# A hashed-attention and two-layer MoE kernel: ScalarE's next exponential and TensorE's next scores put between the two halves of a tile's transposed probabilities

## The chip, the cores and the metric

The kernel runs on one core of a Trainium2 chip. The metric is the device time of one execution in microseconds (us), the median of several runs. Five engines work side by side, each through its own list of instructions in the order in which the program writes them: TensorE (PE; its weight loads are listed as PEld), VectorE (DVE), ScalarE (ACT), GpSimd (POOL) and SyncE (SP), which issues most DMAs. They meet at semaphores: an instruction that waits holds all that stand behind it on its engine.

## The reference

```python
def _attn_ref(q, k, v, proj):                   # (2, 8, 768, 64) each; proj (64, 6)
    ...
    mask = q_bucket[:, :, :, None] == k_bucket[:, :, None, :]   # signs of q @ proj, k @ proj
    scores = scale * np.matmul(q, k.transpose(0, 1, 3, 2))
    scores = np.where(mask, scores, -1000000000.0)
    scores = scores - np.max(scores, axis=-1, keepdims=True)
    attn = np.exp(scores)
    attn = attn / (np.sum(attn, axis=-1, keepdims=True) + 1e-09)
    return np.matmul(attn, v).astype(np.float32)

def reference(**kwargs):
    ...
    attn_out = _attn_ref(**attn_kwargs)
    x = np.ascontiguousarray(attn_out.transpose(0, 2, 1, 3)).reshape(B * S, H * D)
    x = _moe_ref(x=x, **moe_kwargs)      # silu(x @ w_gate) * (x @ w_val) @ w_out
    return _moe2_ref(x=x, **moe2_kwargs) # leaky(x @ w_in) @ w_out
```

## The kernel before

All matrix products run on operands that are split into a rounded high part and a low part (the rest), so that a product takes two or three matmuls. The attention comes first (to about 280 us), the two MoE layers follow; the change touches the attention alone.

The attention works on 96 **tiles**: tile g holds 128 rows of the scores of one head against all 768 keys. Six tiles make a head, twelve a pair of heads (`STEPS = 12`); below, a **slot** is a tile's number within its pair, 0 to 11. Each engine's part of tile g:

- TensorE `scores(g)` (L953, L956): four matmuls into two of four score banks of PSUM. They run two tiles ahead: `scores(g+2)` stands in the loop at tile g.
- VectorE `row_max(g)` (L687) reduces the scores, and `row_bias(g)` (L695) makes the bias and scale of the exponential from the maximum. Both also run two tiles ahead.
- ScalarE `exps(g)` (L535) writes the probabilities `prob`, 128 x 768, with the row sums.
- TensorE transposes `prob` in two halves of three 128 x 128 blocks (L902), each into a bank of a **ring** of three PSUM banks (`RING = 3`).
- ScalarE `read_unit(("P", g, hf))` (L509) rounds a transposed half into `pt_hi`; VectorE `prob_lo(g, hf)` (L680) writes the rest, PSUM minus `pt_hi`, into `pt_lo`. The low part is the last reader of the bank: `lo_ok` frees it.
- TensorE `values(n, third)` (L977) multiplies a group of three finished tiles with v, a third of it (four matmuls) in each of the three tiles that follow. When the third third is done, ScalarE's `move_part` (L548) copies half of the result to `o_part`, VectorE's `x_sum` (L726) adds the other half, and only then may the next group's first third begin (`osum_ok`). `x_sum` stands in VectorE's loop at slots 0, 3, 6 and 9, ahead of the low parts.

Eight **extra units** per pair share the ring with the halves: at slots 0 and 1 the transposes of the next pair's k (read by ScalarE, L520), at 4 and 6 the hash projections `b` (six matmuls, L925 to L933; read by VectorE as `bits`, L715), at 3 and 7 the last pair's inverse row sums `R` (read by VectorE as `xf`, L737), at 9 and 10 the transposes of q of the pair after next (read by ScalarE, L515). TensorE issues a tile's unit after that tile's `values`; VectorE reads it at the start of the next tile, ahead of `x_sum` and the low parts. A unit may be written when what the ring held three units earlier has been read (`open_unit`). GpSimd splits q, k, v and the results into high and low parts (L402, L405).

The order is written out by hand in the program of each engine:

```python
# TensorE, tile g            # ScalarE, tile g            # VectorE, tile g
transposes of (g, 0), (g, 1) read_unit(("P", g, 0))       reader of extras(g - 1); x_sum
scores(g + 2)                read_unit(("P", g, 1))       prob_lo(g, 0); prob_lo(g, 1)
values(...)                  exps(g + 1)                  row_max(g + 2)
extras(g)                    reads q, k; move_part        row_bias(g + 2)
```

Of the kernel before, what the change touches and what calls it, by code (L numbers as in the profile page):

```python
# [10 lines left out]
P = 128  # L11
# [17 lines left out]
TILES = HEADS * NT  # L29
# [20 lines left out]
def extras(g):  # L50

    p, s = divmod(g, STEPS)
    if s not in EXTRAS:
        return []
    kind, hf, ahead = EXTRAS[s]
    return [(kind, p + ahead, hf)] if 0 <= p + ahead < PAIRS else []
# [20 lines left out]
def moe_attention_kernel(nc, q, k, v, proj, w_gate, w_val, w_out, w2_in, w2_out, alpha, out):  # L77
# [9 lines left out]
    with ctx:  # L87
        def sb(name, shape, dt=fp32, stack=ctx):
            return stack.enter_context(nc.sbuf_tensor(name, shape, dt))
# [38 lines left out]
        prob = sb("prob", [P, 2, S], stack=att)  # L128
# [89 lines left out]
        def bank(unit):  # L218
            return RING0 + UNIT_AT[unit] % RING

        def head_rows(hd):

            return slice(hd % 2 * D, hd % 2 * D + D)
# [4 lines left out]
        def half(hf):  # L228
            return slice(hf * HALF, hf * HALF + HALF)

        def t_cols(t):
            return slice(t * P, t * P + P)
# [268 lines left out]
        def _(act):  # L501
            def read_unit(unit):

                act.wait_ge(ring_full, UNIT_AT[unit] + 1)
                u = psum[:, bank(unit), 0:HALF]
                kind, at, hf = unit
                if kind == "P":
                    t = at % GROUP
                    nc.scalar.activation(pt_hi[:, at // GROUP % 2, 3 * hf:3 * hf + 3, t_cols(t)],  # L509
                                         u.rearrange("p (k n) -> p k n", k=3), ACT.Copy).then_inc(hi_ok, 1)  # L510
                elif kind == "q":
                    if at > 1:

                        act.wait_ge(q_split, at - 1)
                    nc.scalar.activation(tq[:, half(hf)], u, ACT.Copy).then_inc(tq_ok, 1)  # L515
                else:
                    if at > 1:

                        act.wait_ge(k_split, at - 1)
                    nc.scalar.activation(tk[:, half(hf)], u, ACT.Copy, scale=SCALE).then_inc(tk_ok, 1)  # L520
# [9 lines left out]
            def exps(g):  # L530
                u, s0 = g % 12, SCORE_BANKS[g % 2]
                p, s = divmod(g, STEPS)

                act.wait_ge(bias_ok, g + 1)
                nc.scalar.activation(prob[:, g % 2, :].rearrange("p (h n) -> p h n", h=2),  # L535
                                     psum[:, s0:s0 + 2, 0:HALF], ACT.Exp,
                                     bias=rbias[:, u, 0:1], scale=rbias[:, u, 1:2],
                                     accum_out=rsum[:, p % 2, s // NT, s % NT:s % NT + 1]).then_inc(exp_ok, 1)

            def move_part(n):  # L540

                hd = n // NG

                act.wait_ge(av_ok, n + 1)
                if n >= 2:

                    act.wait_ge(osum_ok, n - 1)
                nc.scalar.activation(o_part[head_rows(hd), n % 2, :], psum[other_rows(hd), OUT_BANK, 0:HALF],  # L548
                                     ACT.Copy).then_inc(part_ok, 1)
# [24 lines left out]
            exps(0)  # L574
            for g in range(TILES):
                read_unit(("P", g, 0))
                read_unit(("P", g, 1))
                if g + 1 < TILES:
                    exps(g + 1)
                for unit in extras(g):  # L580
                    if unit[0] in ("q", "k"):
                        read_unit(unit)
                if g % GROUP == GROUP - 1 and g >= 2 * GROUP - 1:
                    move_part(g // GROUP - 1)
# [85 lines left out]
        def _(dve):  # L670
# [4 lines left out]
            def prob_lo(g, hf):  # L675

                dve.wait_ge(hi_ok, 2 * g + hf + 1)
                u = psum[:, bank(("P", g, hf)), 0:HALF]
                part = (slice(None), g // GROUP % 2, slice(3 * hf, 3 * hf + 3), t_cols(g % GROUP))
                nc.vector.tensor_tensor(pt_lo[part], u.rearrange("p (k n) -> p k n", k=3),  # L680
                                        pt_hi[part].bitcast(fp32), ALU.subtract).then_inc(lo_ok, 1)
# [17 lines left out]
            def row_sums(p):  # L699

                dve.wait_ge(exp_ok, STEPS * p + STEPS)
                nc.vector.tensor_scalar(rinv[:, p % 2], rsum[:, p % 2], 1e-9, None, ALU.add).then_inc(inv_step, 1)

            def row_inverse(p):
                dve.wait_ge(inv_step, p + 1)
                nc.vector.reciprocal(rinv[:, p % 2], rinv[:, p % 2]).then_inc(inv_ok, 1)
# [11 lines left out]
            def x_sum(n):  # L718
                hd, hf = divmod(n, NG)
                rows = head_rows(hd)  # L720
                if hd > 1:

                    dve.wait_ge(xf_ok, 2 * (hd // 2 - 1) + hf + 1)

                dve.wait_ge(part_ok, n + 1)
                nc.vector.tensor_tensor(o_sum[rows, hf, :], psum[rows, OUT_BANK, 0:HALF], o_part[rows, n % 2, :],  # L726
                                        ALU.add).then_inc(osum_ok, 1)
# [60 lines left out]
            for g in range(TILES):  # L788
                if g > 0:
                    for unit in extras(g - 1):  # L790
                        other_unit(unit)
                if g % GROUP == 0 and g >= 2 * GROUP:
                    x_sum(g // GROUP - 2)
                prob_lo(g, 0)
                prob_lo(g, 1)
                if g + 2 < TILES:
                    row_max(g + 2)
                if g % STEPS == 0 and g > 0:
                    row_sums(g // STEPS - 1)
                if g + 2 < TILES:  # L800
                    row_bias(g + 2)
                if g % STEPS == 0 and g > 0:
                    row_inverse(g // STEPS - 1)
            row_sums(PAIRS - 1)
            x_sum(GROUPS - 2)
            row_inverse(PAIRS - 1)
# [75 lines left out]
        def _(pe):  # L882
            def open_unit(unit):
                idx = UNIT_AT[unit]
                if idx >= RING:

                    kind, at, hf = UNITS[idx - RING]
                    if kind == "P":
                        pe.wait_ge(lo_ok, 2 * at + hf + 1)
                    elif kind == "q":  # L890
                        pe.wait_ge(tq_ok, 2 * at - 1 + hf)
                    elif kind == "k":
                        pe.wait_ge(tk_ok, 2 * at - 1 + hf)
                    elif kind == "b":
                        pe.wait_ge(bits_ok, 2 * at + hf + 1)
                    else:
                        pe.wait_ge(xf_ok, 2 * at + hf + 1)
                return psum[:, bank(unit), :]

            def transposes(u, tiles):  # L900
                for n, tile in enumerate(tiles):
                    ins = nc.tensor.transpose(u[:, n * P:n * P + P], tile, ident[:, :])  # L902
                ins.then_inc(ring_full, 1)

            def turned(unit):

# [36 lines left out]
            def scores(g):  # L943
                hd, t = divmod(g, NT)
                slot, s0 = hd % SLOTS, SCORE_BANKS[g % 2]
                if t == 0:

                    pe.wait_ge(head_in[slot], HEAD_IN * (hd // SLOTS + 1))
                if g >= 2:

                    pe.wait_ge(exp_ok, g - 1)
                for hf in range(2):
                    nc.tensor.matmul(psum[:, s0 + hf, 0:HALF], qa[:, slot, t_cols(t)], ka[:, slot, half(hf)],  # L953
                                     start=True, stop=False)
                for hf in range(2):
                    ins = nc.tensor.matmul(psum[:, s0 + hf, 0:HALF], qb[0:76, slot, t_cols(t)],  # L956
                                           kb[0:76, slot, half(hf)], start=False, stop=True)
                ins.then_inc(scored, 1)
# [45 lines left out]
            for g in range(TILES):  # L1004

                pe.wait_ge(exp_ok, g + 1)
                for hf in range(2):
                    u = open_unit(("P", g, hf))
                    transposes(u, [prob[:, g % 2, t_cols(n)] for n in range(3 * hf, 3 * hf + 3)])
                if g + 2 < TILES:  # L1010
                    scores(g + 2)
                if g >= GROUP:
                    values(g // GROUP - 1, g % GROUP)
                for unit in extras(g):
                    other_unit(unit)
# [149 lines left out]
```

## Time and profile before

| | us |
|---|---|
| median of 3 runs (855.63 to 856.56) | 855.71 |
| the profiled execution's own time | 856.38 |
| its span, first to last instruction | 854.6 |
| attention, first to last exponential start (tiles 0 to 95) | 23.10 to 273.48 |
| PE busy over the span | 822.7 (96%) |
| DVE / ACT / POOL busy over the span | 527.5 / 386.6 / 311.6 |

A row of the timeline is: start in us from the span's start, duration in us, engine, line, operation, what it writes and reads, how many instructions are merged in the row, and in brackets how long the engine was idle before it and which instruction ended that. A row "x2" gives the time from the first one's start to the last one's end. Engines are pipelined: the next instruction can start a little before the last has ended. `PEclk` is the granted TensorE clock as a share of full speed.

### The profile page before, as it was taken

The page shows a single profiled execution, that of the slowest core. Times are in us where ns is not written, and L with a number is a line of the kernel's source. Part 1 is how long each engine was busy: PE and PEld are TensorE (multiplying, and loading weights), DVE is VectorE, ACT ScalarE, POOL GpSimd, SP SyncE. Part 2 cuts the span into 40 slices and gives each one's busy share as a digit, 9 for nine tenths or more (in the row PEclk, how much of TensorE's full clock was granted, in tenths as well). Part 3 has the DMA queues.
Part 4 walks back from the last instruction along what each step waited for, and adds up shares of the span by engine and source line. Part 5 has one row for each costly group of instructions (what it writes and reads, how often), then busy time and mean ns, then how long its engine had stood idle before and what let it go on. Part 6 is the DMA issues. An engine that isn't in the chain of part 4 may idle for free.

```text
span 854.6 us, 13061 instructions
## 1 busy us (share of the span) xinstructions
PE 822.7 (96%) x4656; PEld 768.9 (90%) x4656; DVE 527.5 (62%) x766; ACT 386.6 (45%) x673; POOL 311.6 (36%) x188
## 2 busy tenths in 40 slices
PE   4899999999998999999999999999999999999998
PEld 3788889889887999999988989999999999899896
DVE  2889999999998578780044434347878303443433
ACT  2687887887887343432222222234344222222222
POOL 3323433432411445454432323234545533232231
PEclk8799999999999999999999999999999999999999
DMA  9935635635520021212122122142121222221212
GB/s 212 204 83 126 148 82 119 148 84 116 112 57 1 25 71 52 68 37 74 56 75 74 52 71 68 42 148 74 49 74 37 62 61 74 74 65 57 74 37 75
DMA packets 99667, 68.76 MB, mean 80 GB/s; under 512 B 31921, under 2 KB 87729, under 8 KB 99633
## 3 DMA queue, kind: packets, MB, share of 16 engines
q1 hardware_dynamic: 97824, 67.34, 29.9%
q10 hardware_dynamic: 1808, 0.98, 0.5%
q8 instruction: 20, 0.33, 0.2%
q14 instruction: 15, 0.11, 0.0%
HBM read 45.10 MB, written 3.15 MB: 56 GB/s over the span
## 4 chain that ended last, share of the span: by engine, by line
PE 85%; ACT 9%; DVE 3%; DMA 1%; issue 1%; SPq 0%
PE psum L1024 22%; PE psum L1026 22%; PE psum L1025 22%; PE psum L902 8%; PE psum L977 5%; ACT prob L535 4%; ACT pt_hi L509 4%; PE psum L953 2%; PE psum L956 2%; DVE negmax L687 1%; DVE pt_lo L680 1%; DMA kb<-bits 1%; DMA raw_k<-k 1%; DVE o_sum L726 0%; PE psum L925 0%
## 5 line engine op out<-in xcount | busy, mean ns | idle before, releaser
L458 POOL TENSOR_TENSOR w_lo<-w_raw,w_hi 128x1024 fp32r<-128x1024 f32 x74 | 177.4, 2398 | 270.1 <-ACT w_hi L559 270.1
L1024 PE MATMUL psum<-x_hi,w_hi 128*128 128x384 f32 x640 | 214.7, 335 | 1.7 <-DVE gf L850 1.7
L1026 PE MATMUL psum<-x_hi,w_lo 128*128 128x384 f32 x640 | 214.2, 335 | 0.0
L1025 PE MATMUL psum<-x_lo,w_hi 128*128 128x384 f32 x640 | 214.0, 334 | 0.0
L559 ACT ACTIVATE w_hi<-w_raw 128x1024 fp32r<-128x1024 f32 x74 | 78.4, 1060 | 173.2 <-PE psum L1026 173.1
L821 DVE RECIPROCAL expg<-expg 128x768 f32<-128x768 f32 x24 | 118.9, 4953 | 40.0 <-ACT expg L599 40.0
L1024 PEld LDWEIGHTS psum<-x_hi,w_hi 128*128 128x128 f32 x640 | 120.1, 188 | 4.4 <-issue 2.3
L1025 PEld LDWEIGHTS psum<-x_lo,w_hi 128*128 128x128 f32 x640 | 120.2, 188 | 1.3
L1026 PEld LDWEIGHTS psum<-x_hi,w_lo 128*128 128x128 f32 x640 | 120.1, 188 | 0.0
L680 DVE TENSOR_TENSOR pt_lo<-psum,pt_hi 128x384 fp32r<-128x384 f32 x192 | 98.0, 552 | 16.6 <-ACT pt_hi L509 15.5
L848 DVE TENSOR_SCALAR neg<-psum,alpha_c 128x384 f32<-128x384 f32 x64 | 39.3, 614 | 103.6 <-PE psum L1026 103.6
L509 ACT ACTIVATE pt_hi<-psum 128x384 fp32r<-128x384 f32 x192 | 83.9, 488 | 41.1 <-PE psum L902 36.8
L535 ACT ACTIVATE prob<-psum,rbias 128x768 f32<-128x768 f32 x96 | 95.8, 998 | 5.5 <-DVE rbias L695 5.5
L687 DVE TENSOR_REDUCE negmax<-psum 128x1 f32<-128x768 f32 x96 | 91.0, 948 | 8.0 <-PE psum L956 7.9
L902 PE MATMUL psum<-ident,prob 128*128 128x128 f32 x576 | 83.7, 282 | 11.1 <-ACT prob L535 11.0
L622 ACT ACTIVATE g_hi<-gf 128x384 fp32r<-128x384 f32 x64 | 33.6, 525 | 131.1 <-DVE gf L850 131.1
L902 PEld LDWEIGHTS psum<-ident,prob 128*128 128x128 f32 x576 | 63.9, 142 | 28.6 <-ACT prob L535 26.0
L1026 PE MATMUL psum<-w_hi,g_lo 128*128 128x512 f32 x192 | 75.7, 394 | 0.0
L1024 PE MATMUL psum<-w_hi,g_hi 128*128 128x512 f32 x192 | 75.6, 394 | 0.0
L1025 PE MATMUL psum<-w_lo,g_hi 128*128 128x512 f32 x192 | 75.6, 394 | 0.0
L482 POOL TENSOR_TENSOR s_lo<-sf,s_hi 128x768 f32 x24 | 44.2, 1842 | 75.8 <-ACT s_hi L605 75.8
L977 PE MATMUL psum<-pt_hi,vs 128*128 128x384 f32 x192 | 66.4, 346 | 3.3 <-DVE o_sum L726 2.5
(93 smaller groups left out, 1230.9 us busy)
## 6 DMA issues: line engine op xcount, KB each, us to landing
w_raw<-moe_w_in SPq DMA_DIRECT2D x30, 256.0 KB, 2.8
w_raw<-moe_w_out SPq DMA_DIRECT2D x30, 256.0 KB, 2.9
w_raw<-moe_w_gate SPq DMA_DIRECT2D x24, 256.0 KB, 3.0
w_raw<-moe_w_val SPq DMA_DIRECT2D x24, 256.0 KB, 3.3
w_raw<-moe_w_out SPq DMA_DIRECT2D x32, 192.0 KB, 2.6
ka<-tk_hi SPq DMA_DIRECT2D x30, 192.0 KB
raw_k<-k SPq DMA_DIRECT2D x16, 192.0 KB, 3.3
raw_v<-v SPq DMA_DIRECT2D x8, 384.0 KB, 3.4
```

Of the source, the lines that this page charges most:

```text
L458: nc.gpsimd.tensor_tensor(w_lo[:, slot, :], w_raw[:, slot, :], w_hi[:, slot, :].bitcast(fp32), ALU.subtract).then_inc(wlo_ok, 1)
L509: nc.scalar.activation(pt_hi[:, at // GROUP % 2, 3 * hf:3 * hf + 3, t_cols(t)], u.rearrange("p (k n) -> p k n", k=3), ACT.Copy).then_inc(h ...
L535: nc.scalar.activation(prob[:, g % 2, :].rearrange("p (h n) -> p h n", h=2), psum[:, s0:s0 + 2, 0:HALF], ACT.Exp, bias=rbias[:, u, 0:1], s ...
L559: nc.scalar.activation(w_hi[:, slot, :], w_raw[:, slot, :], ACT.Copy).then_inc(whi_ok, 1)
L680: nc.vector.tensor_tensor(pt_lo[part], u.rearrange("p (k n) -> p k n", k=3), pt_hi[part].bitcast(fp32), ALU.subtract).then_inc(lo_ok, 1)
L687: nc.vector.tensor_reduce(negmax[:, u, 0:1], psum[:, s0:s0 + 2, 0:HALF], AX.XY, ALU.max, negate=True).then_inc(max_ok, 1)
L821: nc.vector.reciprocal(expg[:, s], expg[:, s]).then_inc(silu_step, 1)
L902: ins = nc.tensor.transpose(u[:, n * P:n * P + P], tile, ident[:, :])
L977: ins = nc.tensor.matmul(psum[:, OUT_BANK, 0:HALF], vs[:, hd // 2 % 2, hd % 2, kt, :], part[:, n % 2, kt, :], start=kt == 0 and part is pt_hi,
L1024: nc.tensor.matmul(dst, ah, bh, start=first and n == 0, stop=False)
L1025: nc.tensor.matmul(dst, ah, bl, start=False, stop=False)
L1026: ins = nc.tensor.matmul(dst, al, bh, start=False, stop=last and n == len(pairs) - 1)
```

## The change

The work is the same; the order within a tile is another on three engines. On TensorE `scores(g+2)` moves between the two halves' transposes. On ScalarE `exps(g+1)` moves between the two halves' roundings. On VectorE the low part of a tile's second half moves to the next tile, behind that tile's extra unit and `x_sum`. The ring's list of units is as it was.

```diff
@@ ScalarE
             for g in range(TILES):
                 read_unit(("P", g, 0))
-                read_unit(("P", g, 1))
                 if g + 1 < TILES:
                     exps(g + 1)
+                read_unit(("P", g, 1))
                 for unit in extras(g):
@@ VectorE
                 if g % GROUP == 0 and g >= 2 * GROUP:
                     x_sum(g // GROUP - 2)
+                if g > 0:
+                    prob_lo(g - 1, 1)
                 prob_lo(g, 0)
-                prob_lo(g, 1)
                 if g + 2 < TILES:
                     row_max(g + 2)
...
+            prob_lo(TILES - 1, 1)
             row_sums(PAIRS - 1)
@@ TensorE
+            def turned_probs(g, hf):
+                u = open_unit(("P", g, hf))
+                transposes(u, [prob[:, g % 2, t_cols(n)] for n in range(3 * hf, 3 * hf + 3)])
...
                 pe.wait_ge(exp_ok, g + 1)
-                for hf in range(2):
-                    u = open_unit(("P", g, hf))
-                    transposes(u, [prob[:, g % 2, t_cols(n)] for n in range(3 * hf, 3 * hf + 3)])
+                turned_probs(g, 0)
                 if g + 2 < TILES:
                     scores(g + 2)
+                turned_probs(g, 1)
                 if g >= GROUP:
                     values(g // GROUP - 1, g % GROUP)
```

Two places of the order, with the semaphores that an instruction waits for. TensorE after a projection unit (slot 4 into slot 5, the first row is the unit's last matmul). Before:

```order
L933 MATMUL psum<-tk_hi,pr_lo 128x384
L902 MATMUL psum<-ident,prob 128x128 [waits lo_ok,exp_ok]
L902 MATMUL psum<-ident,prob 128x128 x2
L902 MATMUL psum<-ident,prob 128x128 [waits lo_ok]
L902 MATMUL psum<-ident,prob 128x128 x2
L953 MATMUL psum<-ka,qa 128x384 [waits exp_ok]
L953 MATMUL psum<-ka,qa 128x384
L956 MATMUL psum<-kb,qb 128x384 x2
L977 MATMUL psum<-pt_hi,vs 128x384 [waits lo_ok]
```

and in the change:

```order
L939 MATMUL psum<-tk_hi,pr_lo 128x384
L904 MATMUL psum<-ident,prob 128x128 [waits lo_ok,exp_ok]
L904 MATMUL psum<-ident,prob 128x128 x2
L959 MATMUL psum<-ka,qa 128x384 [waits exp_ok]
L959 MATMUL psum<-ka,qa 128x384
L962 MATMUL psum<-kb,qb 128x384 x2
L904 MATMUL psum<-ident,prob 128x128 [waits lo_ok]
L904 MATMUL psum<-ident,prob 128x128 x2
L983 MATMUL psum<-pt_hi,vs 128x384 [waits lo_ok]
```

The second half's transposes, with their wait for a low part, stand now behind the scores and right ahead of the values. ScalarE around a `move_part` (the copy to `o_part`), before:

```order
L535 ACTIVATE prob,rsum<-psum,rbias 128x768 [waits bias_ok]
L548 ACTIVATE o_part<-psum 64x384 [waits osum_ok,av_ok]
L509 ACTIVATE pt_hi<-psum 128x3x128 [waits ring_full] x2
L535 ACTIVATE prob,rsum<-psum,rbias 128x768 [waits bias_ok]
L509 ACTIVATE pt_hi<-psum 128x3x128 [waits ring_full] x2
```

and in the change:

```order
L535 ACTIVATE prob,rsum<-psum,rbias 128x768 [waits bias_ok]
L509 ACTIVATE pt_hi<-psum 128x3x128 [waits ring_full]
L548 ACTIVATE o_part<-psum 64x384 [waits osum_ok,av_ok]
L509 ACTIVATE pt_hi<-psum 128x3x128 [waits ring_full]
L535 ACTIVATE prob,rsum<-psum,rbias 128x768 [waits bias_ok]
```

The exponential stands now between the roundings of the two halves, and one rounding stands between an exponential and the copy to `o_part`.

## Rows read from the trace of the kernel before

**Rows 1.** Stretches: busy us (x instructions) of PE, PEld, DVE, ACT, POOL; clock; DMA.
```profile
100.00:200.00 100.00, 96.45 (x624) 87.69 (x622) 92.57 (x185) 80.75 (x176) 37.22 (x36) 1.00 0.55 122
```

**Rows 2.** Timeline of ScalarE, tiles 68 and 69 (slots 8 and 9).
```profile
204.61 1.00 ACT L535 ACTIVATE prob<-psum,rbias 128x768 f32<-128x768 f32 x1
206.33 0.87 ACT L509 ACTIVATE pt_hi<-psum 128x384 fp32r<-128x384 f32 x2 [0.64 <-PE psum L902]
207.09 1.00 ACT L535 ACTIVATE prob<-psum,rbias 128x768 f32<-128x768 f32 x1
208.20 0.49 ACT L548 ACTIVATE o_part<-psum 64x384 f32<-64x384 f32 x1
```

**Rows 3.** Timeline of TensorE: a projection unit, then tile 66; the wait at tile 69.
```profile
196.69 0.34 PE L925 MATMUL psum<-tq_hi,pr_hi 128*128 128x384 f32 x1
...
197.74 0.82 PE L902 MATMUL psum<-ident,prob 128*128 128x128 f32 x6
198.31 0.60 PE L953 MATMUL psum<-ka,qa 128*128 128x384 f32 x2
...
199.09 0.34 PE L977 MATMUL psum<-pt_hi,vs 128*128 128x384 f32 x1
...
208.23 0.87 PE L902 MATMUL psum<-ident,prob 128*128 128x128 f32 x6 [0.21 <-ACT prob L535]
208.86 0.59 PE L953 MATMUL psum<-ka,qa 128*128 128x384 f32 x2
```

**Rows 4.** Timeline of VectorE, tiles 68 and 69.
```profile
206.41 0.56 DVE L737 TENSOR_TENSOR xf<-psum,o_sum 128x384 f32<-128x384 f32 x1
206.88 1.01 DVE L680 TENSOR_TENSOR pt_lo<-psum,pt_hi 128x384 fp32r<-128x384 f32 x2
207.81 0.95 DVE L687 TENSOR_REDUCE negmax<-psum 128x1 f32<-128x768 f32 x1
208.79 0.16 DVE L695 SCALAR_TENSOR_TENSOR rbias<-negmax 128x2 f32<-128x2 f32 x1
208.87 0.55 DVE L726 TENSOR_TENSOR o_sum<-psum,o_part 64x384 f32<-64x384 f32 x1
209.34 0.55 DVE L680 TENSOR_TENSOR pt_lo<-psum,pt_hi 128x384 fp32r<-128x384 f32 x1
```

**Rows 5.** Timeline of VectorE after the projection unit of rows 3.
```profile
197.94 0.68 DVE L715 TENSOR_SCALAR bits<-psum,thr,gain 128x384 fp32r<-128x384 f32 x1
198.79 1.02 DVE L680 TENSOR_TENSOR pt_lo<-psum,pt_hi 128x384 fp32r<-128x384 f32 x2 [0.17 <-ACT pt_hi L509]
...
200.79 0.55 DVE L726 TENSOR_TENSOR o_sum<-psum,o_part 64x384 f32<-64x384 f32 x1
```

**Rows 6.** Timeline of all engines, from the read of k at slot 1 to slot 3.
```profile
189.46 0.49 ACT L520 ACTIVATE tk<-psum 128x384 f32<-128x384 f32 x1 [0.16 <-PE psum L902]
...
190.94 1.83 POOL L405 TENSOR_TENSOR tk_lo<-tk,tk_hi 128x768 fp32r<-128x768 f32 x1
...
192.38 0.41 DVE L695 SCALAR_TENSOR_TENSOR rbias<-negmax 128x2 f32<-128x2 f32 x1
...
192.82 0.56 DVE L726 TENSOR_TENSOR o_sum<-psum,o_part 64x384 f32<-64x384 f32 x1
...
193.41 0.56 DVE L680 TENSOR_TENSOR pt_lo<-psum,pt_hi 128x384 fp32r<-128x384 f32 x1
...
193.53 0.41 PE L977 MATMUL psum<-pt_hi,vs 128*128 128x384 f32 x1
```

**Rows 7.** Timeline of VectorE, slots 0 to 3 of the next pair.
```profile
216.72 0.56 DVE L726 TENSOR_TENSOR o_sum<-psum,o_part 64x384 f32<-64x384 f32 x1
...
219.24 0.16 DVE L695 SCALAR_TENSOR_TENSOR rbias<-negmax 128x2 f32<-128x2 f32 x1
...
219.64 1.02 DVE L680 TENSOR_TENSOR pt_lo<-psum,pt_hi 128x384 fp32r<-128x384 f32 x2
...
224.47 0.56 DVE L726 TENSOR_TENSOR o_sum<-psum,o_part 64x384 f32<-64x384 f32 x1
```

## The prediction, as it was written before the changed kernel ran

> **What bounds the kernel now.** I read the stretches first: between 100 and 200 us PE is busy 96.45, DVE 92.57 and ACT 80.75 of 100 us, at full clock [rows 1]. No engine is free enough to say which one sets the pace, so the next view is the timeline. A tile's exponential starts at 204.61, the next at 207.09: 2.48 us [rows 2]. Between them stands a loop over two engines: the transposes start 1.14 after an exponential's start (207.09 to 208.23) [rows 2, 3], the first rounding 1.72 after it, the second 0.38 later (the pair takes 0.87, one 0.49), the exponential 0.38 after that [rows 2]. TensorE stood idle before the transposes, ACT before the rounding. So in tiles without an extra unit this loop is the bound, not an engine's load. VectorE needs less: two low parts and the maximum's start 0.93, maximum to bias 0.98, bias to the next 0.08, together 2.0 [rows 4].
>
> From one `x_sum` to the next, three tiles apart, the trace has 7.97 (192.82 to 200.79), 8.08 (to 208.87), 7.85 (to 216.72) and 7.75 (to 224.47): 31.65 us per pair [rows 4 to 7].
>
> **What the change removes.** The second rounding leaves the loop: exponential, transposes, first rounding, next exponential is 1.72 + 0.38 = 2.10. That is 0.38 less per tile, where nothing else waits. Moving instructions within an engine adds no work; no DMA is touched, and SP's waits follow the loads and splits as before. TensorE's own work is 12 times 2.05 (six transposes 0.57, scores 0.78, four values at a projection's 1.05/6 each) [rows 3], plus six transposing units at half of 0.57 or a little more (0.33, with what the next in line gives back) and two projections at 1.05: 28.7 per pair. VectorE's is 12 times 2.0 and, for four `x_sum`, two `xf`, two `bits` and the row sums, some 4.5: 28.5. So 31.65 could fall to 28.7 at most.
>
> **What it adds.** Three waits, all through the low part of a second half, which VectorE now writes one tile later, behind the unit's reader and `x_sum`.
>
> 1. The ring. After a unit, the second half of tile g+1 takes the bank that the second half of tile g had. TensorE must hold these transposes until that low part is done, and the values and the next unit stand behind them. Before, it had long been written.
> 2. `move_part` is one rounding (0.38) later than 1.11 after the exponential (207.09 to 208.20) [rows 2], and it must be done before the next group's values and, through `x_sum`, before the low parts, the maximum and the bias of the tile after next.
> 3. The bias. It now ends shortly before the exponential that needs it. Rows 6 show what delays it: a bias began at 192.38 and took 0.41 instead of 0.16; it ended at 192.79, GpSimd's split that began at 190.94 for 1.83 at 192.77. From the read of k to the `x_sum` behind that bias, 3.36 (189.46 to 192.82), the chain runs through GpSimd.
>
> The times follow from a chain through one pair; each link is a wait or an order in the program, so the pair cannot be shorter than the chain. The links:
>
> - `x_sum` to low part 0.59 in the second head of a pair [rows 6], 0.47 in the first; two low parts 0.93; maximum 0.98; bias 0.08 [rows 4], with the row sums 0.40 [rows 7]; `xf` to low part 0.47 [rows 4].
> - Low part to the transposes that wait for it: not in the trace. A low part lasts 0.55 [rows 4]; bounds are 0.55 and 0.71, which `x_sum` to the values takes [rows 6]. I take 0.65, nearer to the transposes' own rows than to the values': 0.55, 0.06 since six transposes take 0.63 from a stand and 0.57 in flow [rows 3], and 0.04 of hand-over, an estimate between nothing and the 0.16 that `x_sum` leaves (0.71 - 0.55).
> - Those transposes 0.33, values 0.70, a projection to `bits` 1.25 (196.69 to 197.94) [rows 3, 5]; `bits` to the low part 0.60, an estimate: 0.68 less the 0.08 by which `xf` is overlapped; bounds 0.47 and the 0.85 of rows 5, where the low part waited for ScalarE.
> - A transposing unit to its reader 0.52: 1.72 - 1.14 less the 0.06 [rows 2, 3]. Values to `o_part` 0.90: three matmuls at 0.175, and 0.37 as behind the projection's last. `o_part` to `x_sum` 0.67 (208.20 to 208.87) [rows 2, 4]; `x_sum` to values 0.71 [rows 6], these values 0.76 from a stand.
>
> The four legs, `x_sum` to `x_sum`:
>
> - Slot 3 to 6 (units R and b): 0.59 + 0.93 + 0.98 + 0.08 + 0.47 (R's `xf`) + 0.65 + 0.33 + 0.70 + 1.25 (b) + 0.60 + 0.65 + 0.33 + 0.90 + 0.67 = 9.13, against 7.97: **+1.16**.
> - Slot 6 to 9 (b and R): 0.71 + 0.76 + 1.25 + 0.60 + 0.65 + 0.33 + 0.70 + 0.52 + 0.47 + 0.65 + 0.33 + 0.90 + 0.67 = 8.54, against 8.08: **+0.46**.
> - Slot 9 to 0 (q twice): 0.47 + 0.93 + 0.98 + 0.08 + 0.65 + 0.33 + 0.70 + 0.52 + 3.36 = 8.02, against 7.85: **+0.17**.
> - Slot 0 to 3 (k twice): 0.59 + 0.93 + 0.98 + 0.40 + 0.65 + 0.33 + 0.70 + 0.52 + 3.36 = 8.46, against 7.75 (216.72 to 224.47) [rows 7]: **+0.71**.
>
> Together 34.15, +2.50 per pair. Each leg occurs six times among the eight pairs (the first pair has no R and no `x_sum` before slot 6, the last no k, q or b): +15.0. What is left, some 20 tiles of the first pair, the seventh's end and the last pair, has few units; a group of three without any would take 0.47 + 0.93 + 0.98 + 0.21 (bias to exponential, 0.16 and a hand-over) + 2.10 + 1.49 (1.11 and a rounding) + 0.67 = 6.85 against three times 2.48, 0.6 less, but R and b cost there what they cost above. I take -1.5 for all of it, between -5 and +1. The MoE layers do not change. The profiled execution (856.38, span 854.6) becomes 869.9; it stands 0.67 above the median, so the median becomes 855.71 + 13.5 = **869.2 us**.
>
> One rule of the Trainium skill speaks on the first wait. TensorE: Matmul & The Clock Gate, Step-by-step: what each phase is for, says that TensorE can pull a weight load ahead of matmuls in flight. In the new wait only the bank is missing, not the probabilities, so by that rule the 0.06 of a start from a stand would fall away: 36 waits (six per pair, six pairs) times 0.06, 2.2 us less, 867.0. No row here shows a wait for a bank alone; the sum above keeps rows 3.
>
> **The rivals.**
>
> - *The low parts come in time, and the short loop shows.* Then the pair goes toward the 28.7 of TensorE's own work; at half that gain, 1.5 for each of eight pairs, the time is 844; at all of it 832. For it: the loop of 2.48 is plain in rows 2 and really cut. Against it: after a projection TensorE has 0.33 + 0.70 of transposes and scores to do before it needs the bank, while `bits`, the low part and the hand-over take 0.20 + 0.60 + 0.65 = 1.45. It would need `bits` to be read 0.4 sooner. Chance 0.12.
> - *Gain and loss cancel.* With `bits` to low part at 0.47, the hand-over at 0.55 and no wait for GpSimd (0.38 + 0.53 + 0.47 + 0.98 + 0.08 = 2.44 in place of 3.36 in two legs, 0.53 being a rounding and its hand-over), the chain is 31.5 long: 855.7. Chance 0.05.
> - *GpSimd stops the bias more often.* The two splits of v follow those of k at once, and those of `xf` follow each R; a bias caught at the start of one loses up to 1.83 - 0.16 = 1.7 [rows 6]. One more such catch of 1.0 in two legs of six pairs gives 12 more: 881. It decides where a bias starts inside a split and its exponential is already due. The Trainium skill, SBUF — State Buffer, Who interferes with whom, has this as a lock: a VectorE instruction with two SBUF inputs and a GpSimd one that reads SBUF exclude each other, and the first to start keeps the port. Chance 0.08.
>
> **How the numbers follow.** The forecast has 0.75; its own range, with the 36 hand-overs at 0.55 to 0.71 (-3.6 to +2.2), twelve `bits` at 0.47 to 0.85 (-1.6 to +3.0), the ends at -5 to +1 taken together, is 861 to 877. For 8 in 10 I reach down to the cancelling case, 857, and up toward the third rival, 878. A measurement of this kernel can tell about 0.2% (1.7 us) from no change. Slower by more: 0.75 + 0.08 = 0.83; within: 0.05; faster: 0.12.
>
> **What the profile would show.** If right: `x_sum` starts about 34 us apart per pair, with the longest leg from slot 3 to 6; TensorE idle ahead of the second half's transposes in tiles behind a unit, released by VectorE's `pt_lo`, about 0.4 behind a projection; ACT's exponential waiting for `rbias`; exponentials 2.1 to 2.3 apart only where no unit and no `x_sum` stands; PE's share between 100 and 200 us below 92%. It would be wrong if these transposes never wait for `pt_lo`, if the legs with b are no longer than before, or if the time went outside the attention.

## The result, and the profile after

The changed kernel takes 866.77 us (median of 4 runs, 866.38 to 868.07), the kernel before 855.67 beside it: ratio 1.0132, 95% interval 1.0120 to 1.0145. It is slower by 11.1 us; the forecast was slower by 13.5, 869.2 in a range of 857 to 878.

The profiled execution took 866.5 with a span of 864.7, 10.1 more than before. All of it is in the attention. The first exponential starts at 22.49 instead of 23.10 and the last at 283.70 instead of 273.48; from there to the end of the span it is 581.0 us against 581.1. Between 100 and 200 us:

```profile
100.00:200.00 100.00, 92.24 (x589) 81.64 (x588) 89.01 (x173) 77.21 (x166) 33.90 (x32) 1.00 0.49 110
```

Every engine does less per us than in [rows 1], at the same full clock: PE 92.24 instead of 96.45, DVE 89.01 instead of 92.57. No work was added: over the whole span PE's busy time grew by 1.3 us, DVE's by 4.5 and ACT's by 4.1, where the execution grew by 10.1 (DVE's share holds the longer biases shown below). So it is waits that lengthen the work. The profile page's shares by engine of the chain that ended last (followed back from the last instruction to what released it) say whose, first before, then after:

```profile
PE 85%; ACT 9%; DVE 3%; DMA 1%; issue 1%; SPq 0%
```

```profile
PE 77%; DVE 14%; ACT 3%; SPq 3%; issue 2%; DMA 1%; POOL 0%; DVEq 0%; POOLq 0%
```

ScalarE leaves the chain (9 to 3%): the loop of 2.48 is no longer the bound. VectorE enters it (3 to 14%). The waits of after between 100 and 200 us name its instructions (columns: us in total, times, the longest):

```profile
PEld psum L904 <- DVE pt_lo L680: 10.4, 18, 1.0
PE psum L904 <- DVE pt_lo L680: 4.2, 12, 0.7
PE psum L983 <- DVE o_sum L726: 3.7, 6, 0.6
...
DVE o_sum L726 <- ACT o_part L548: 2.5, 6, 0.4
```

In the same stretch of before, TensorE waited for no `pt_lo`, VectorE not for `o_part`, and for `o_sum` there is only this:

```profile
PE psum L977 <- DVE o_sum L726: 0.5, 3, 0.2
```

One **leg** (the stretch from one `x_sum` to the next, three tiles) shows all of it, slot 3 to slot 6 of a pair. Timeline of VectorE after:

```profile
200.77 0.56 DVE L726 TENSOR_TENSOR o_sum<-psum,o_part 64x384 f32<-64x384 f32 x1
201.37 1.02 DVE L680 TENSOR_TENSOR pt_lo<-psum,pt_hi 128x384 fp32r<-128x384 f32 x2
202.31 0.95 DVE L687 TENSOR_REDUCE negmax<-psum 128x1 f32<-128x768 f32 x1
203.29 0.17 DVE L695 SCALAR_TENSOR_TENSOR rbias<-negmax 128x2 f32<-128x2 f32 x1
203.39 0.56 DVE L737 TENSOR_TENSOR xf<-psum,o_sum 128x384 f32<-128x384 f32 x1
203.87 1.01 DVE L680 TENSOR_TENSOR pt_lo<-psum,pt_hi 128x384 fp32r<-128x384 f32 x2
...
206.81 0.68 DVE L715 TENSOR_SCALAR bits<-psum,thr,gain 128x384 fp32r<-128x384 f32 x1 [0.88 <-PE psum L939]
207.41 1.01 DVE L680 TENSOR_TENSOR pt_lo<-psum,pt_hi 128x384 fp32r<-128x384 f32 x2
...
209.88 0.55 DVE L726 TENSOR_TENSOR o_sum<-psum,o_part 64x384 f32<-64x384 f32 x1 [0.40 <-ACT o_part L548]
```

and of TensorE in the same stretch:

```profile
202.58 0.49 PE L904 MATMUL psum<-ident,prob 128*128 128x128 f32 x3
202.82 0.59 PE L959 MATMUL psum<-ka,qa 128*128 128x384 f32 x2
...
204.47 0.55 PE L904 MATMUL psum<-ident,prob 128*128 128x128 f32 x3 [0.70 <-DVE pt_lo L680]
204.77 0.42 PE L983 MATMUL psum<-pt_hi,vs 128*128 128x384 f32 x1
...
205.56 0.34 PE L931 MATMUL psum<-tq_hi,pr_hi 128*128 128x384 f32 x1
...
206.61 0.49 PE L904 MATMUL psum<-ident,prob 128*128 128x128 f32 x3
...
208.01 0.55 PE L904 MATMUL psum<-ident,prob 128*128 128x128 f32 x3 [0.21 <-DVE pt_lo L680]
208.31 0.42 PE L983 MATMUL psum<-pt_hi,vs 128*128 128x384 f32 x1
```

Read them as one zigzag. The low part that begins at 203.87 frees the bank, and 0.60 later the transposes of the second half start after 0.70 of idling. The values and the projection `b` stand behind them, so VectorE gets its `bits` only at 206.81, after 0.88 of idling; the low part behind `bits` frees the next bank, and the transposes that need it start at 208.01. The wait has turned into a loop between VectorE and TensorE that the kernel before did not have. ScalarE closes it:

```profile
203.49 0.99 ACT L535 ACTIVATE prob<-psum,rbias 128x768 f32<-128x768 f32 x1
...
207.14 0.49 ACT L509 ACTIVATE pt_hi<-psum 128x384 fp32r<-128x384 f32 x1 [1.59 <-PE psum L904]
207.53 0.99 ACT L535 ACTIVATE prob<-psum,rbias 128x768 f32<-128x768 f32 x1
...
208.59 0.49 ACT L509 ACTIVATE pt_hi<-psum 128x384 fp32r<-128x384 f32 x1
...
209.29 0.49 ACT L548 ACTIVATE o_part<-psum 64x384 f32<-64x384 f32 x1 [0.20 <-PE psum L983]
```

The exponential follows a single rounding after 0.39, as the change wants; but its tile began 4.04 after the one before it (203.49 to 207.53), where a tile with the same unit took 3.11 before:

```profile
195.91 1.00 ACT L535 ACTIVATE prob<-psum,rbias 128x768 f32<-128x768 f32 x1
...
199.02 1.00 ACT L535 ACTIVATE prob<-psum,rbias 128x768 f32<-128x768 f32 x1
```

The second new cost is at the end of the legs that pass through the reads of q and k. VectorE, then GpSimd:

```profile
199.75 0.99 DVE L695 SCALAR_TENSOR_TENSOR rbias<-negmax 128x2 f32<-128x2 f32 x1
```

```profile
198.88 1.84 POOL L405 TENSOR_TENSOR tk_lo<-tk,tk_hi 128x768 fp32r<-128x768 f32 x1
```

The bias ends at 200.74, GpSimd's split at 200.72; the `x_sum` at 200.77 stands behind it. The bias before [rows 6] was caught in the same way for 0.41. Fifteen of the 96 biases last over 0.25 us in both kernels (called **stopped** below), but their excess over 0.16, added up row by row, is 12.0 us after and 5.5 before.

### The profile page after: what moved, and what is told of

Read it like the earlier page. It is cut to its first block, busy times and chain, and to the rows that moved or that the text cites. A ratio compares the mean times of both kernels' runs of the same rounds, so it can differ in the third digit from the quotient of the medians.

```text
span 864.7 us, 13061 instructions
## 1 busy us (share of the span) xinstructions
PE 824.0 (95%) x4656; PEld 765.3 (89%) x4656; DVE 532.0 (62%) x766; ACT 390.7 (45%) x673; POOL 312.1 (36%) x188
## 4 chain that ended last, share of the span: by engine, by line
PE 77%; DVE 14%; ACT 3%; SPq 3%; issue 2%; DMA 1%; POOL 0%; DVEq 0%; POOLq 0%
PE psum L1029 22%; PE psum L1031 22%; PE psum L1030 22%; DVE pt_lo L680 6%; PE psum L983 4%; PE psum L904 4%; DVE negmax L687 4%; SPq L265 2%; DVE o_sum L726 1%; DVE bits L715 1%; DVE rbias L695 1%; ACT pt_hi L509 1%; DVE xf L737 1%; ACT prob L535 1%; ACT o_part L548 1%
## 5 line engine op out<-in xcount | busy, mean ns | idle before, releaser
L509 ACT ACTIVATE pt_hi<-psum 128x384 fp32r<-128x384 f32 x192 | 94.1, 490 | 39.8 <-PE psum L904 38.8
L904 PE MATMUL psum<-ident,prob 128*128 128x128 f32 x576 | 98.6, 281 | 13.8 <-DVE pt_lo L680 10.4
L680 DVE TENSOR_TENSOR pt_lo<-psum,pt_hi 128x384 fp32r<-128x384 f32 x192 | 98.3, 546 | 10.7 <-ACT pt_hi L509 10.2
L904 PEld LDWEIGHTS psum<-ident,prob 128*128 128x128 f32 x576 | 68.4, 142 | 35.6 <-DVE pt_lo L680 24.4
L983 PE MATMUL psum<-pt_hi,vs 128*128 128x384 f32 x192 | 72.4, 377 | 8.9 <-DVE o_sum L726 8.7
```

The costliest lines, as they stand in the source:

```text
L983: ins = nc.tensor.matmul(psum[:, OUT_BANK, 0:HALF], vs[:, hd // 2 % 2, hd % 2, kt, :], part[:, n % 2, kt, :], start=kt == 0 and part is pt_hi,
```

## The experiments

The theory: the time is lost because (a) the low part of a second half is written a tile later, behind a unit's reader and `x_sum`, and frees its bank too late; (b) the bias and what stands behind it are delayed by GpSimd's splits, now with no slack; (c) `o_part` is one rounding later. The rival: the new order of roundings, exponential, transposes and scores costs time in itself. The kernel before stood at 855.4 to 855.7 beside all runs.

**1. Low part first.** On VectorE the late low part moves ahead of the unit's reader and `x_sum`; all else is as in the change.

```diff
                 if g > 0:
+                    prob_lo(g - 1, 1)
                     for unit in extras(g - 1):
                         other_unit(unit)
                 if g % GROUP == 0 and g >= 2 * GROUP:
                     x_sum(g // GROUP - 2)
-                if g > 0:
-                    prob_lo(g - 1, 1)
```

> The changed kernel with one thing moved: VectorE writes the low part of the last tile's second half ahead of the unit's reader (bits, xf) and of x_sum, not behind them. Theory (late low parts hold the ring and with it TensorE): behind R and b the second half's transposes wait no longer, the two b legs fall most; 855 to 861 us. Rival (TensorE pays for going back and forth between transposes and scores, or ScalarE for its new order, whatever VectorE does): 865 to 868 us, as the change.

Measured: 857.88, ratio 1.0025 (1.0015 to 1.0035). 8.9 of the 11.1 us are back; the leg from slot 3 to 6, the longest of after, falls from 9.11 to 7.97 (the leg from 9 to 0 grows, from 8.05 to 8.21), and TensorE waits for no `pt_lo` between 100 and 200 us. (a) holds. What is left shows in another wait, with twice the total of after's, and in 29 stopped biases instead of 15:

```profile
PE psum L982 <- DVE o_sum L726: 7.9, 10, 1.1
```

**2. Maxima in PSUM.** The change, with the row maximum written into a free column of its score bank instead of SBUF, so that the bias reads one SBUF operand (`limit`, a constant) and not two. The cut leaves out the allocation and filling of `limit` and of the bank's second free column.

```diff
-                nc.vector.tensor_reduce(negmax[:, u, 0:1], psum[:, s0:s0 + 2, 0:HALF], AX.XY, ALU.max,
+                nc.vector.tensor_reduce(psum[:, s0, 400:401], psum[:, s0:s0 + 2, 0:HALF], AX.XY, ALU.max,
...
-                nc.vector.scalar_tensor_tensor(rbias[:, u, :], negmax[:, u, 0:1].to_broadcast([P, 2]),
-                                               -MASKED * SCALE / 2, negmax[:, u, :], ALU.is_lt,
+                nc.vector.scalar_tensor_tensor(rbias[:, u, :], limit[:, :], psum[:, s0, 400:401],
+                                               psum[:, s0, 400:402], ALU.is_gt,
```

> The changed kernel with the row maxima written to spare columns of the score bank in PSUM, so that row_bias reads one input from SBUF (a constant) instead of two and GpSimd's splits should not stop it. Theory: no bias longer than 0.25 us, the legs with k and q (slots 0 to 3, 9 to 0) lose up to 0.9 each, less where another chain takes over; 859 to 864 us. Rival (the bias has slack, GpSimd does not matter): 865 to 868 us.

Measured: 861.02, ratio 1.0060 (1.0043 to 1.0077); 5.75 us back. The bias's line in the change and here (columns behind the count: shortest, median and longest in ns, first and last start):

```profile
L695 DVE SCALAR_TENSOR_TENSOR rbias<-negmax x96: 160/160/995, 22.3 to 283.5; 128x2 f32<-128x2 f32 x96
```

```profile
L695 DVE SCALAR_TENSOR_TENSOR rbias<-limit,psum x96: 220/221/223, 23.1 to 278.4; 128x2 f32<-128x2 f32 x96
```

Not one of 96 is stopped. The legs through GpSimd shrink (slot 0 to 3 from 8.29 to 7.80, 9 to 0 from 8.05 to 7.58), those through b and R stay (9.15 and 8.49), and TensorE's waits for `pt_lo` stay too (5.2 us, 13 times). So (a) and (b) are two costs, largely on different legs.

**3. Both edits.**

> Both edits together: the second half's low part first on VectorE, and the maxima in PSUM. Theory: each of the two late waits hid part of the other's gain, so that together they give more than the sum, and what the short loop of 2.10 us was to bring shows: 845 to 852 us, below the kernel before. Rival (the new order costs something in itself on TensorE or ScalarE): not below 855 us.

Measured: 849.81, ratio 0.9931 (0.9914 to 0.9948). The two together give 17.0 us, more than 8.9 and 5.75 one by one. A likely reason, not tested by itself: with the low part first more biases were stopped (29), which the second edit removes. The kernel is now faster than the one before, with the change's order of roundings, exponential, transposes and scores in place. That speaks against the rival.

**4. The kernel before with the maxima in PSUM.**

> The kernel before with the maxima in PSUM alone. Theory: there the bias has slack of its own, GpSimd's splits reach the exponential only at slots 1 and 4 (periods of 2.84 and 2.74 us instead of 2.48); these fall to 2.48, about 4 us over seven pairs at most: 851.5 to 854.5 us. If a bias that reads PSUM is slower and on the path: 856 us or more.

Measured: 853.43, ratio 0.9979 (0.9968 to 0.9989): 2.1 us below before. The edit is worth 2.1 us in the kernel before and 5.75 in the changed one. Most of that difference is the length of the stops, 5.5 us in all before and 12.0 after: per us of stopping it is 0.38 and 0.48 us. Against this kernel, number 3 is still 3.6 us faster, so not all of its gain is the PSUM edit. But from pair to pair (twelve exponentials) the two are alike in the steady pairs, 31.34 here and 31.27 in number 3. The 3.6 us stand at the ends, where units are few: the first pair takes 32.04 here and 30.60 there, the seventh 31.42 and 30.61, the last (eleven distances) 27.38 and 26.05. With the unit behind the values, the shorter loop of 2.10 brings next to nothing in a steady pair, even with (a) and (b) gone. (c) is still in number 3: TensorE waits 3.6 us for `o_sum` there between 100 and 200 us (13 times), a wait that number 4 does not have. Both edits with `o_part` ahead as well were not run.

**5. Units between.** If the short loop is good and only the ring is late, the unit belongs between the halves. TensorE issues it behind the scores and ahead of the second half's transposes, the ring's list follows, ScalarE reads q and k ahead of the second rounding, VectorE writes the low part behind the unit's reader but ahead of `x_sum`.

```diff
-        units += [("P", g, 0), ("P", g, 1)] + extras(g)
+        units += [("P", g, 0)] + extras(g) + [("P", g, 1)]
...
                 if g + 2 < TILES:
                     scores(g + 2)
+                for unit in extras(g):
+                    other_unit(unit)
                 turned_probs(g, 1)
                 if g >= GROUP:
                     values(g // GROUP - 1, g % GROUP)
-                for unit in extras(g):
-                    other_unit(unit)
```

> The changed kernel with the extra unit of a tile moved on all engines: on TensorE from behind the values to between the scores and the second half's transposes, in the ring's list likewise; ScalarE reads q and k ahead of the second rounding; on VectorE the late low part stands behind the unit's reader but ahead of x_sum. The row maxima stay in SBUF. Theory: the unit now fills the time in which TensorE waited for the late low part, the values and with them o_part come right before the next tile, and the bias gets slack against GpSimd: pairs of about 30.3 us instead of 33.9, 840 to 845 us. Rival (the order exponential between roundings or scores between halves costs something in itself): not below 853 us.

Measured: 842.92, ratio 0.9849 (0.9832 to 0.9865), 12.7 us below before and 23.9 below the change. TensorE between 100 and 200 us:

```profile
100.00:200.00 100.00, 98.73 (x655) 91.55 (x654) 97.15 (x193) 85.13 (x185) 37.19 (x35) 1.00 0.54 119
```

PE is at 98.73. Its timeline around a unit R has no wait left; R is followed by the second half's transposes and these by the values, 0.25 later:

```profile
195.40 0.49 PE L904 MATMUL psum<-ident,r_wide 128*128 128x128 f32 x3
...
195.73 0.49 PE L904 MATMUL psum<-ident,prob 128*128 128x128 f32 x3
...
195.98 0.42 PE L983 MATMUL psum<-pt_hi,vs 128*128 128x384 f32 x1
```

And ScalarE comes near the short loop: exponentials 2.22 and 2.11 apart at the end of the seventh pair, which has no units of q.

```profile
230.35 0.98 ACT L535 ACTIVATE prob<-psum,rbias 128x768 f32<-128x768 f32 x1
...
232.57 0.99 ACT L535 ACTIVATE prob<-psum,rbias 128x768 f32<-128x768 f32 x1
...
234.68 0.99 ACT L535 ACTIVATE prob<-psum,rbias 128x768 f32<-128x768 f32 x1
```

In the steady pairs the 2.10 itself does not appear: by medians the distances are 2.22 once, 2.38 to 2.47 nine times, 2.83 and 3.54 in the two tiles behind a projection; the kernel before has 2.48 in eight of the twelve. Number 5 takes a pair in 30.3 us, as its expectation had it; the 28.7 of TensorE's own work is not reached, although its busy share reads 98.73. It moves the unit on three engines at once, and the kernel before was not run with its units between the halves: how much of the 12.7 us the unit's place would bring without the shorter loop stays open.

**6. Units between, and the maxima in PSUM** (the edits of 5 and 2).

> The last kernel with the row maxima in PSUM as well. Theory: GpSimd's stops of the bias hardly reach the exponential in that order, so it stays within 2 us of the last kernel: 839 to 846 us. If they still do: 3 to 6 us faster than the last kernel.

Measured: 841.93, ratio 0.9836 (0.9820 to 0.9853), the lowest median of all. It is 1.0 below number 5, but the runs of the two overlap (841.52 to 842.69 and 842.39 to 843.38). In number 5 biases are stopped 14 times still, 8.0 us in excess, and it hardly matters. That TensorE, at 98.73 of 100, leaves another engine's delay slack again is the likely reason; it was not followed.

**7. Values ahead.** The change, with the values ahead of the second half's transposes on TensorE, so that a missing bank no longer holds them.

```diff
-                turned_probs(g, 1)
                 if g >= GROUP:
                     values(g // GROUP - 1, g % GROUP)
+                turned_probs(g, 1)
```

> The changed kernel with one thing moved on TensorE: the values stand ahead of the second half's transposes, so that the wait for the late low part holds only these transposes and the unit, not the values. Theory: o_part and x_sum come sooner behind b and R, the legs from slot 3 to 9 shorten by 0.5 to 1 us, the others stay or lose a little, since the second rounding comes later: 858 to 864 us. Rival (the ring's wait is hidden or does not matter): 865 to 868 us.

Measured: 867.57, ratio 1.0139 (1.0122 to 1.0156): no gain, a miss. The waits for `pt_lo` are gone from the list of waits, but TensorE waits 10.2 us for `o_sum` instead of 3.7. Timeline of all engines around an `x_sum`:

```profile
206.78 0.49 ACT L509 ACTIVATE pt_hi<-psum 128x384 fp32r<-128x384 f32 x1 [0.27 <-PE psum L904]
...
207.29 0.49 ACT L548 ACTIVATE o_part<-psum 64x384 f32<-64x384 f32 x1
...
207.88 0.55 DVE L726 TENSOR_TENSOR o_sum<-psum,o_part 64x384 f32<-64x384 f32 x1 [0.50 <-ACT o_part L548]
...
208.58 0.41 PE L983 MATMUL psum<-pt_hi,vs 128*128 128x384 f32 x1 [0.77 <-DVE o_sum L726]
```

The last of the old group's values began at 206.07 and lasted 0.34, but the copy to `o_part` stands behind the second rounding, which now waits for the transposes that were put behind the values. In the legs, 3 to 6 falls from 9.11 to 8.63, while 6 to 9 grows from 8.49 to 8.62 and 9 to 0 from 8.05 to 8.15; the last pair takes 1.0 longer than in the change. Relieving (a) made (c) worse, and in the whole time nothing was left.

**8. TensorE's part undone.** The change, with TensorE's order as before (both halves' transposes, then the scores).

```diff
                 turned_probs(g, 0)
+                turned_probs(g, 1)
                 if g + 2 < TILES:
                     scores(g + 2)
-                turned_probs(g, 1)
```

> The changed kernel with TensorE's part undone: both halves are transposed ahead of the scores, as before the change; ScalarE's and VectorE's parts stay. Theory: the second half's transposes wait for a low part that VectorE writes only in this tile, and the scores stand behind that wait, then the maximum, the bias and the exponential: the chain goes once around all engines per tile, about 38 us per pair, 890 to 905 us. Rival (going back and forth between transposes and scores is what costs): back toward 856 us.

Measured: 896.62 (one run), about 30 above the change, far more than the 3 us or less by which runs of one kernel differ here; the steady pairs take 38.2. The scores then wait with the transposes, and VectorE's maximum behind them. Waits between 100 and 200 us:

```profile
PE psum L904 <- DVE pt_lo L680: 17.7, 21, 1.4
...
DVE negmax L687 <- PE psum L962: 16.3, 21, 0.9
```

The scores between the halves are thus the part of the change that hides most of the late low part, not a cost.

**9. Values and `o_part` ahead.** Number 7, and on ScalarE `move_part` ahead of the second rounding.

```diff
                 if g + 1 < TILES:
                     exps(g + 1)
+                if g % GROUP == GROUP - 1 and g >= 2 * GROUP - 1:
+                    move_part(g // GROUP - 1)
                 read_unit(("P", g, 1))
                 for unit in extras(g):
...
-                if g % GROUP == GROUP - 1 and g >= 2 * GROUP - 1:
-                    move_part(g // GROUP - 1)
```

> The kernel with the values ahead of the second half's transposes, and on ScalarE the copy to o_part ahead of the second rounding as well. It asks why the values alone gave nothing. Theory: o_part stood behind the second rounding, which had moved back with its transposes, so that x_sum came no sooner and the values of the next group, now ahead of the second half and the unit, waited for it; with the copy ahead of the rounding x_sum comes up to 0.7 us sooner in the legs that end at slots 6 and 9: 857 to 863 us, and TensorE's waits for o_sum fall below 6 us in 100. Rival (the order of transposes and values itself costs TensorE time): 865 to 868 us as without the copy ahead.

Measured: 857.05, ratio 1.0018 (1.0009 to 1.0028). One rounding moved is worth 10.5 us against number 7, and the legs that end at slots 6 and 9 fall from 8.63 and 8.62 to 8.04 and 8.14, so the place of `o_part` was what number 7 lost by. The copy was not moved by itself in the changed kernel; what (c) costs there was not measured apart. The wait fell less than expected (below 6 was expected):

```profile
PE psum L983 <- DVE o_sum L726: 7.0, 12, 0.9
```

What remains of it was not followed further.

## Why the prediction was right, and which terms were off

The verdict and the mechanism held: the chain through the late low part sets the pair. Runs 1 and 2 take (a) and (b) away one at a time; 9 takes (c) away only on top of number 7's order. The legs, `x_sum` to `x_sum`, in the steady pairs:

| leg | before | forecast | after |
|---|---|---|---|
| slot 3 to 6 | 7.97 | 9.13 | 9.11 |
| slot 6 to 9 | 8.08 | 8.54 | 8.49 |
| slot 9 to 0 | 7.85 | 8.02 | 8.05 |
| slot 0 to 3 | 7.75 | 8.46 | 8.29 |
| pair | 31.65 | 34.15 | 33.94 |

**The links.** The leg from 3 to 6 can be checked link by link in the rows of after above. Low part to transposes 0.60 (203.87 to 204.47, 207.41 to 208.01) where 0.65 was taken; transposes to values 0.30, taken 0.33; values behind a wait to the unit 0.79, taken 0.70; projection to `bits` 1.25 and `bits` to low part 0.60, both as taken; values to `o_part` 0.98, taken 0.90; `o_part` to `x_sum` 0.59, taken 0.67. The sum is within 0.02 partly because these errors cancel: 0.24 too long in five links, 0.22 too short in the others. The read of k to the `x_sum` behind GpSimd's split took 3.38 (197.39 to 200.77), taken 3.36.

**The hand-over, row against rule.** The links show a start from a stand in the transposes themselves: 0.30 to the values after a wait, 0.24 to the scores in flow (202.58 to 202.82). The weight loads waited for the bank too, 10.4 us of `PEld` above, and the load of the transposes at 204.47 starts with them and not ahead:

```profile
204.47 0.31 PEld L904 LDWEIGHTS psum<-ident,prob 128*128 128x128 f32 x3 [1.02 <-DVE pt_lo L680]
```

The rule of the Trainium skill (TensorE: Matmul & The Clock Gate, Step-by-step: what each phase is for), that weights load ahead of matmuls in flight, is not seen in these waits for a bank. That 867.0, the time which the prediction gave for that rule, lies near the 866.77 does not speak for it. The forecast had put the 0.06 into the 0.65, and its 0.33 was above the 0.30 that already holds the start from a stand; measured, the two links take 0.90 together, not 0.98.

**The term that was mis-sized: the row sums.** The step was "the row sums 0.40 [rows 7]" in the leg from 0 to 3, forecast +0.71 and measured +0.53. Timeline of VectorE after, at the same place:

```profile
228.81 0.16 DVE L702 TENSOR_SCALAR rinv<-rsum 128x12 f32<-128x12 f32 x1
228.93 0.16 DVE L695 SCALAR_TENSOR_TENSOR rbias<-negmax 128x2 f32<-128x2 f32 x1
229.01 0.23 DVE L706 RECIPROCAL rinv<-rinv 128x12 f32<-128x12 f32 x1
229.16 0.96 DVE L680 TENSOR_TENSOR pt_lo<-psum,pt_hi 128x384 fp32r<-128x384 f32 x2
```

From bias to low part it is 0.23. The 0.40 of before held something else, which a row of before's ScalarE shows:

```profile
219.12 0.87 ACT L509 ACTIVATE pt_hi<-psum 128x384 fp32r<-128x384 f32 x2
```

The low part at 219.64 waited for the first of these two roundings, which takes 0.49 alone and so ended at 219.61. A gap between two rows of one engine was booked as that engine's work. That is 0.17 in each of six legs, 1.0 us.

**The ends.** -1.5 was taken for all that lies outside the 24 legs, between -5 and +1; it came to -3.2, of which 0.6 is the earlier first exponential. That part is chance: over the eleven traces it starts anywhere from 22.31 to 23.35. From exponential to exponential the first pair fell from 32.85 to 31.70 and the last from 27.29 to 26.72. In the last pair, with few units, the short loop shows as it was worked out: the shortest distance of two exponentials is 2.10 (261.76 to 263.86). In the steady pairs it is never under 2.44; that sign, as the prediction put it, came true only from the last tiles of the seventh pair on. Even there most distances are 2.24 to 2.41. With the legs, 13.3 instead of 15.0 (1.0 from the row sums, 0.4 from one leg of 8.33 in before's own execution, the rest spread over the legs), this gives the 10.1 between the profiled executions. The medians are 11.1 apart because that of before ran 0.7 above its median and that of after 0.3 below. So 1.7 of what the forecast had too much is in the legs and 1.7 in the ends, which were a round guess.

**Other signs.** PE's share was 92.24, just above the "below 92". The wait behind a projection reads 0.21 in the row, not 0.4; but the row counts from the end of the scores. From start to start the transposes came 1.40 behind the first half's (206.61 to 208.01), 0.37 more than the 0.33 + 0.70 of work between them, so the 0.4 was sound. ScalarE's wait for `rbias` hardly appears as such (4 times, the same 5.5 us in all as before): the long bias costs by holding the `x_sum` behind it.

**The rivals.** "The low parts come in time, and the short loop shows" was wrong for this change. In number 5 the low parts do come in time, and its 842.92 lies at the 844 that the rival gave for half its gain; but the loop of 2.10 does not show in the steady pairs there, so the number agrees better than the mechanism. "Cancel" did not happen; its 855.7 was not worked out to the end, for by its own terms (a chain of 31.5, and the -1.5 of the ends) it comes to about 853. "GpSimd stops the bias more often" did not either; the count stayed at 15, and the forecast already held the two catches per pair that cost, in its 3.36.

## What to carry to other kernels

When an instruction that frees a buffer moves later, follow the buffer and not the engine: find who takes it next, what stands behind that taker, and how the chain comes back to the one that frees. A shorter loop pays only if nothing else holds the same place: here the same reordering went from 1.3% slower to 1.5% faster when the extra unit was put between the halves. Before a gap between two rows is booked as work, ask what else ended there.

## What the runs showed of the hardware

A bias with two SBUF operands that starts inside a split of GpSimd ended within about 0.02 us of the end of the instruction it met, in all 15 cases of before and all 15 of after: 0.41 us long in the case shown of before and 0.99 in that of after, instead of 0.16. GpSimd's instruction need not have two operands. In number 5, 13 of the 14 stopped biases met its rounding with one (L402) and ended less than 0.01 us behind it; VectorE, then GpSimd:

```profile
82.52 0.78 DVE L695 SCALAR_TENSOR_TENSOR rbias<-negmax 128x2 f32<-128x2 f32 x1
```

```profile
82.46 0.83 POOL L402 TENSOR_SCALAR tq_hi<-tq 128x768 fp32r<-128x768 f32 x1 [4.59 <-ACT tq L515]
```

With one SBUF operand and the maximum in PSUM it takes 0.22, 0.06 more, and 96 of 96 last the same, in the changed kernel and in the one before alike. That this trade pays even in a kernel whose collisions are mostly hidden (2.1 us in number 4) was not expected.
